# Signalling the last products of a pass tile by tile, so that each output tile is evicted and stored by itself

## The chip, the cores and the metric

The kernel runs on one core of a Trainium2 chip. The metric is the device time of one execution in microseconds (us), as the median of several runs.

## The reference

The input goes through masked attention and then through two feed-forward blocks. The change lies in the second block alone:

```python
def _moe2_ref(x, w_a, w_b, w_out) -> np.ndarray:      # x 1152 x 512, w_a and w_b 512 x 1536, w_out 1536 x 512
    a = x @ w_a
    b = x @ w_b
    return (a * b @ w_out).astype(np.float32)

def reference(**kwargs):
    ...
    attn_out = _attn_ref(**attn_kwargs)               # batch 2, 8 heads, 576 tokens, width 64, top 32 keys
    ...
    x = _moe_ref(x=x, **moe_kwargs)                   # 512 -> 2048 -> 512, with a slope for negative values
    return _moe2_ref(x=x, **moe2_kwargs)
```

## The kernel before, in words

Each engine has its own program, written out in order by hand; the engines meet through semaphores. Attention and the first feed-forward block fill the first 420 us or so. They leave an intermediate of 1152 tokens by 512 in DRAM. The second block then takes it in three passes (`PASSES2`) of 384 tokens (`N2`), that is three tiles of 128 tokens a pass (`TILES2`). Every fp32 operand is held as a high and a low part, so that one product is made of three matmuls.

In a pass, `second_pass(t)` on TensorE loops over 12 slices `f` of 128 of the 1536 hidden columns (`FC2`). For each slice it runs 24 matmuls of 384 columns (`times_w`, L1020 to L1022): 12 make `a` in PSUM bank `f % 2` and 12 make `b` in bank `2 + f % 2`. Behind them comes `times_w_o` for the slice before: for each of the three token tiles `j`, three matmuls of 512 columns (L1033 to L1035) that add to bank `4 + j`. So banks 4, 5 and 6 gather the output of the pass over its 12 slices. After the twelfth slice's `times_w` two calls of `times_w_o` follow each other, for slices 10 and 11; the latter ends the pass.

ScalarE copies `a` out of PSUM (L701) and VectorE multiplies it by `b` (L796); ScalarE makes the high part (L705) and VectorE the low part (L799), and `times_w_o` waits for that. The semaphore `ab_used` rises by 1 with the last matmul of each `times_w_o` and has two uses. L705 waits for it before it overwrites one of two buffers, and ScalarE's eviction of the output waits for it at the end of a pass (L713). That eviction is three copies of 128x512 (L715) from banks 4, 5 and 6 to `o_sb`, each signalling `o2_out`. SyncE waits for each `o2_out` and stores the tile of 256 KB to DRAM (L423). From the second pass on, ScalarE also waits before the eviction until the stores of the pass before have landed (`stored`). At the very end SyncE waits until all nine stores have landed; nothing follows.

The order on the queues around the change: on ScalarE the three evictions stand between L705 of the pass's last slice and L701 of the next pass's first slice. On SyncE the nine stores are its last transfers.

```python
                act.wait_ge(ab_used, t * FC2 + FC2)
                for j in range(TILES2):
                    nc.scalar.activation(o_sb[:, j, :], ps[:, 4 + j, :], ACT.Copy).then_inc(o2_out, 1)
```

Of the kernel before, what the change touches and what calls it, by code (L numbers as in the profile page):

```python
# [12 lines left out]
DC, FC1, FC2 = DM // P, F1 // P, F2 // P  # L13
# [6 lines left out]
TILES2 = N2 // P  # L20
# [27 lines left out]
def attention_ffn(nc, qT, kT, v, w_in, w_out, alpha, w_a, w_b, w_o, out):  # L48
# [5 lines left out]
    with ctx:  # L54
# [79 lines left out]
        def sem(name):  # L134
            return ctx.enter_context(nc.semaphore(name))
# [59 lines left out]
        abhi_done = sem("abhi_done")  # L195
        ablo_done = sem("ablo_done")
        ab_used = sem("ab_used")
        o2_out = sem("o2_out")
        stored = sem("stored")
        block = ctx.enter_context(nc.Block())  # L200
# [90 lines left out]
        def w2_place(c):  # L291
            return W2_ORDER.index(c) + 1
# [229 lines left out]
        def _(act):  # L522
# [151 lines left out]
            def hi_of_w2(c):  # L674
                raw, hi, _ = w2_chunk(c)
                act.wait_ge(w2_in[c], 16)
                nc.scalar.activation(hi, raw, ACT.Copy).then_inc(w2hi_done, 1)

            def hi_of_y(t, k, bank):
                act.wait_ge(y_turned, t * DC + k + 1)  # L680
                nc.scalar.activation(y_parts[t % 2][:, 0, k, :], ps[:, bank, 0:N2], ACT.Copy).then_inc(yhi_done, 1)
# [16 lines left out]
            def second_pass(t):  # L698
                for f in range(FC2):
                    act.wait_ge(a_full, t * FC2 + f + 1)  # L700
                    nc.scalar.activation(a_sb[:, f % 2, :], ps[:, f % 2, 0:N2], ACT.Copy).then_inc(a_out, 1)  # L701
                    act.wait_ge(ab_done, t * FC2 + f + 1)
                    if f >= 2:
                        act.wait_ge(ab_used, t * FC2 + f - 1)
                    nc.scalar.activation(ab_hi[:, f % 2, :], ab[:, f % 2, :], ACT.Copy).then_inc(abhi_done, 1)  # L705
                    if t == 0:
                        for c in W2_BESIDE.get(f, []):
                            hi_of_w2(c)
                    if t < PASSES2 - 1 and 5 <= f < 5 + DC:
                        hi_of_y(t + 1, f - 5, U)  # L710
                if t:
                    act.wait_ge(stored, t * 16 * TILES2)
                act.wait_ge(ab_used, t * FC2 + FC2)  # L713
                for j in range(TILES2):
                    nc.scalar.activation(o_sb[:, j, :], ps[:, 4 + j, :], ACT.Copy).then_inc(o2_out, 1)  # L715

            for t in range(PASSES2):
                second_pass(t)
# [93 lines left out]
        def _(pe):  # L812
# [212 lines left out]
            def times_w_o(t, f):  # L1025
                pe.wait_ge(ablo_done, t * FC2 + f + 1)
                if t == 0 and f == 0:
                    pe.wait_ge(acc_out, TILES)
                if t == 0 and f % 2 == 0:
                    pe.wait_ge(w2lo_done, w2_place(WAB + f // 2))  # L1030
                for j in range(TILES2):
                    rows = slice(j * P, (j + 1) * P)
                    nc.tensor.matmul(ps[:, 4 + j, :], ab_hi[:, f % 2, rows], wo2[:, 1, f, :], start=(f == 0), stop=False)  # L1033
                    nc.tensor.matmul(ps[:, 4 + j, :], ab_hi[:, f % 2, rows], wo2[:, 0, f, :], start=False, stop=False)  # L1034
                    done = nc.tensor.matmul(ps[:, 4 + j, :], ab_lo[:, f % 2, rows], wo2[:, 1, f, :],  # L1035
                                            start=False, stop=(f == FC2 - 1))
                done.then_inc(ab_used, 1)

            def second_pass(t):
                for f in range(FC2):  # L1040
                    for which in range(2):
                        if t == 0 and f % (FC2 // 2) == 0:
                            pe.wait_ge(w2lo_done, w2_place(f // (FC2 // 2) * 2 * DC + which * DC + DC - 1))
                        times_w((a_full, b_full)[which], 2 * which + f % 2, which, t, f)
                    if f:
                        times_w_o(t, f - 1)
                    if t < PASSES2 - 1 and 5 <= f < 5 + DC:
                        turn_y(t + 1, f - 5, U)
                times_w_o(t, FC2 - 1)
# [40 lines left out]
```

## Time and profile before

| | us |
|---|---|
| median of 3 runs | 650.07 |
| lowest and highest of them | 649.85, 651.4 |
| the profiled execution's own time | 651.94 |
| its span, from the first to the last instruction | 650.2 |
| TensorE busy in the span | 610.3 (94%) |
| VectorE, ScalarE, GpSimd busy | 424.1, 350.8, 286.6 |

The profile is one execution, 1.87 us above the median of the other runs; 1.74 us of its time lie around the span. PE is TensorE's matmuls, PEld its weight loads, DVE VectorE, ACT ScalarE, POOL GpSimd and SPq the transfers that SyncE issues. In the timeline a row gives start, duration, engine, line and operation. TensorE's matmuls overlap each other there, so that the distance of two starts tells what one costs, and not the duration.

### The profile page before, as it was taken

How to read it: one execution, taken by the hardware profiler on the slowest of the kernel's cores; microseconds unless marked ns; L12 is line 12 of the kernel's file. 1: busy time of each engine (PE TensorE's matmuls, PEld its weight loads, DVE VectorE, ACT ScalarE, POOL GpSimd, SP SyncE). 2: the span in 40 equal slices, each digit the busy share in tenths (PEclk: the TensorE clock that was granted, in tenths of full speed). 3: DMA queues.
4: the chain of work that ended last, by engine and by line, in shares of the span. 5: the costliest groups of instructions: out<-in, count | busy, mean ns of one | idle time of the engine just before them, and what ended most of it. 6: DMA issues, size and time to landing. Idle time of an engine off the chain costs nothing.

```text
span 650.2 us, 10854 instructions
## 1 busy us (share of the span) xinstructions
PE 610.3 (94%) x4176; PEld 506.1 (78%) x4176; DVE 424.1 (65%) x847; ACT 350.8 (54%) x630; POOL 286.6 (44%) x281
## 2 busy tenths in 40 slices
PE   6688689999988999999998999999999999999997
PEld 5555566677766788878776878899999999999996
DVE  5999999999999899999999006564321122212111
ACT  3889876678877777777776543453222112121111
POOL 0446677759999897788868660000000000000000
PEclk9997889999999999999999999999999999999999
DMA  8998941342203432133340342730011000010001
GB/s 274 382 375 302 322 175 33 107 143 77 79 22 105 141 86 81 58 96 112 114 131 21 110 170 81 267 123 1 1 49 49 0 1 1 0 49 1 1 1 48
DMA packets 30930, 68.06 MB, mean 105 GB/s; under 512 B 2720, under 2 KB 7328, under 8 KB 30752
## 3 DMA queue, kind: packets, MB, share of 16 engines
q1 hardware_dynamic: 30880, 67.38, 30.5%
q8 instruction: 33, 0.54, 0.3%
q14 instruction: 17, 0.14, 0.1%
HBM read 53.22 MB, written 14.16 MB: 104 GB/s over the span
## 4 chain that ended last, share of the span: by engine, by line
PE 59%; DVE 30%; POOL 6%; issue 3%; ACT 1%; DMA 0%; ACTq 0%; SPq 0%; POOLq 0%
DVE top L736 16%; DVE work L744 14%; PE ps L1022 8%; PE ps L1020 8%; PE ps L1021 8%; PE ps L949 4%; PE ps L1034 4%; PE ps L1035 4%; PE ps L1033 4%; PE ps L913 3%; PE ps L915 3%; PE ps L914 3%; PE ps L883 2%; PE ps L848 2%; PE ps L952 2%
## 5 line engine op out<-in xcount | busy, mean ns | idle before, releaser
L736 DVE MAX8 top<-work 128x8 f32<-128x576 f32 x216 | 152.2, 747 | 0.0
L796 DVE TENSOR_TENSOR ab<-ps,a_sb 128x384 f32<-128x384 f32 x36 | 20.1, 558 | 134.3 <-PE ps L1022 134.3
L744 DVE MATCH_REPLACE8 work<-top,work 128x576 f32<-128x576 f32 x144 | 106.0, 744 | 0.0
L457 POOL TENSOR_TENSOR p_sb<-s_sb,p_sb 128x576 f32<-128x576 f32 x72 | 101.9, 1428 | 6.0 <-ACT p_sb L564 6.0
L1020 PE MATMUL ps<-y_parts,wab 128*128 128x384 f32 x288 | 97.2, 338 | 0.0
L1022 PE MATMUL ps<-y_parts,wab 128*128 128x384 f32 x288 | 96.6, 336 | 0.0
L1021 PE MATMUL ps<-y_parts,wab 128*128 128x384 f32 x288 | 96.4, 335 | 0.0
L570 ACT ACTIVATE p_sb<-p_sb,neg_max 128x576 f32<-128x576 f32 x72 | 56.1, 779 | 47.7 <-POOL p_sb L457 47.6
L913 PE MATMUL ps<-win_hi,xT_parts 128*128 128x512 f32 x144 | 60.4, 419 | 6.6 <-POOL xT_parts L474 4.4
L564 ACT ACTIVATE p_sb<-s_sb,kth_big 128x576 f32<-128x576 f32 x72 | 55.1, 784 | 19.0 <-POOL neg_max L452 19.0
L705 ACT ACTIVATE ab_hi<-ab 128x384 fp32r<-128x384 f32 x36 | 18.9, 525 | 78.0 <-DVE ab L796 78.0
L701 ACT ACTIVATE a_sb<-ps 128x384 f32<-128x384 f32 x36 | 17.7, 492 | 76.8 <-PE ps L1022 76.8
L915 PE MATMUL ps<-win_hi,xT_parts 128*128 128x512 f32 x144 | 57.6, 400 | 0.0
L914 PE MATMUL ps<-win_lo,xT_parts 128*128 128x512 f32 x144 | 57.1, 397 | 0.0
L736 DVE MAX8 top<-s_sb 128x8 f32<-128x576 f32 x72 | 50.7, 746 | 7.8 <-ACT s_sb L549 7.8
L1020 PEld LDWEIGHTS ps<-y_parts,wab 128*128 128x128 f32 x288 | 54.1, 188 | 1.1
L1021 PEld LDWEIGHTS ps<-y_parts,wab 128*128 128x128 f32 x288 | 54.1, 188 | 1.1
L1022 PEld LDWEIGHTS ps<-y_parts,wab 128*128 128x128 f32 x288 | 54.0, 188 | 0.0
L744 DVE MATCH_REPLACE8 work<-top,s_sb 128x576 f32<-128x576 f32 x72 | 53.0, 745 | 0.0
L480 POOL TENSOR_TENSOR neg<-neg,alpha_sb 128x512 f32<-128x512 f32 x32 | 41.2, 1288 | 20.5 <-ACT neg L609 20.4
L862 PE MATMUL ps<-ident,p_sb 128*128 128x128 f32 x288 | 45.8, 283 | 3.5 <-ACT pT L581 3.5
L952 PE MATMUL ps<-wout_hi,g_parts 128*128 128x512 f32 x108 | 44.9, 416 | 1.6 <-POOL g_parts L487 1.6
(96 smaller groups left out, 1355.6 us busy)
## 6 DMA issues: line engine op xcount, KB each, us to landing
v_sb<-in_v SPq DMA_DIRECT2D x36, 320.0 KB, 2.9
s_dram<-keep_sb SPq DMA_DIRECT2D x16, 576.0 KB, 4.8
s_sb<-s_dram SPq DMA_DIRECT2D x16, 576.0 KB, 3.8
k_sb<-in_kT SPq DMA_DIRECT2D x23, 288.0 KB, 4.1
win_raw<-in_w_in SPq DMA_DIRECT2D x4, 1024.0 KB, 8.7
wout_raw<-in_w_out SPq DMA_DIRECT2D x4, 1024.0 KB, 6.3
wab_raw<-in_w_a SPq DMA_DIRECT2D x8, 384.0 KB, 3.9
wab_raw<-in_w_b SPq DMA_DIRECT2D x8, 384.0 KB, 6.0
```

Source lines behind the costliest of these rows:

```text
L457: nc.gpsimd.tensor_tensor(p_sb[:, chain.par, c, :], s_sb[:, chain.slot, c, :], p_sb[:, chain.par, c, :], ALU.subtract).then_inc(masked, 1)
L564: nc.scalar.activation(p_sb[:, pair.par, c, :], s_sb[:, pair.slot, c, :], ACT.Relu, bias=kth_big[:, pair.bound, c:c + 1], scale=-BIG).then ...
L570: nc.scalar.activation(p_sb[:, pair.par, c, :], p_sb[:, pair.par, c, :], ACT.Exp, bias=neg_max[:, pair.bound, c:c + 1], scale=SCALE, accum ...
L736: largest = nc.vector.max(top32[:, pair.par, c, 8 * r:8 * r + 8], work[:, c, :] if r else s_sb[:, pair.slot, c, :])
L744: nc.vector.match_replace(work[:, c, :], top32[:, pair.par, c, 8 * r:8 * r + 8], work[:, c, :] if r else s_sb[:, pair.slot, c, :], -3.0e38)\
L913: nc.tensor.matmul(ps[:, U, :], xT_hi[:, k, :], win_hi[:, k, cols], start=(k == 0), stop=False)
L914: nc.tensor.matmul(ps[:, U, :], xT_hi[:, k, :], win_lo[:, k, cols], start=False, stop=False)
L915: done = nc.tensor.matmul(ps[:, U, :], xT_lo[:, k, :], win_hi[:, k, cols], start=False, stop=(k == DC - 1))
L952: nc.tensor.matmul(ps[:, ACC, :], g_hi[:, n, :], wout_hi[:, f, :], start=(f == 0), stop=False)
L1020: nc.tensor.matmul(ps[:, bank, 0:N2], hi, y_hi[:, k, :], start=(k == 0), stop=False)
L1021: nc.tensor.matmul(ps[:, bank, 0:N2], hi, y_lo[:, k, :], start=False, stop=False)
L1022: done = nc.tensor.matmul(ps[:, bank, 0:N2], lo, y_hi[:, k, :], start=False, stop=(k == DC - 1))
```

## The change

The last `times_w_o` of a pass (slice 11) no longer signals once, through `ab_used`, but three times through a new semaphore `o_full`: with the last of the three matmuls of each token tile. ScalarE waits for one count of it before each of the three evictions, where it waited once before all of them. `ab_used` now counts the other 11 slices of a pass alone, and the number for which L705 (L706 now) waits is adapted. No matmul, eviction or store is added, taken out, or put elsewhere in an engine's order.

```diff
+        o_full = sem("o_full")
...
                     if f >= 2:
-                        act.wait_ge(ab_used, t * FC2 + f - 1)
+                        act.wait_ge(ab_used, t * (FC2 - 1) + f - 1)
...
                 if t:
                     act.wait_ge(stored, t * 16 * TILES2)
-                act.wait_ge(ab_used, t * FC2 + FC2)
                 for j in range(TILES2):
+                    act.wait_ge(o_full, t * TILES2 + j + 1)
                     nc.scalar.activation(o_sb[:, j, :], ps[:, 4 + j, :], ACT.Copy).then_inc(o2_out, 1)
...
                     done = nc.tensor.matmul(ps[:, 4 + j, :], ab_lo[:, f % 2, rows], wo2[:, 1, f, :],
                                             start=False, stop=(f == FC2 - 1))
-                done.then_inc(ab_used, 1)
+                    if f == FC2 - 1:
+                        done.then_inc(o_full, 1)
+                if f < FC2 - 1:
+                    done.then_inc(ab_used, 1)
```

ScalarE's order at the end of the second pass, with its waits, is this before (`o_sb` is the output tile in SBUF, `ps` PSUM, `a_sb` and `ab_hi` are the copy of `a` and the high part of the product):

```order
L701 ACTIVATE a_sb<-ps 128x384 [waits a_full]
L705 ACTIVATE ab_hi<-ab 128x384 [waits ab_used,ab_done]
L715 ACTIVATE o_sb<-ps 128x512 [waits ab_used,stored]
L715 ACTIVATE o_sb<-ps 128x512 x2
L701 ACTIVATE a_sb<-ps 128x384 [waits a_full]
```

And this in the changed kernel, at the same place:

```order
L702 ACTIVATE a_sb<-ps 128x384 [waits a_full]
L706 ACTIVATE ab_hi<-ab 128x384 [waits ab_used,ab_done]
L716 ACTIVATE o_sb<-ps 128x512 [waits o_full,stored]
L716 ACTIVATE o_sb<-ps 128x512 [waits o_full] x2
L702 ACTIVATE a_sb<-ps 128x384 [waits a_full]
```

The rows stand in the same order; the first eviction waits for `o_full` where it waited for `ab_used`, and the other two have a wait of their own.

## Rows read from the trace of the kernel before

**Rows 1.** The page, busy time of each engine, with its share of the span.

```profile
PE 610.3 (94%) x4176; PEld 506.1 (78%) x4176; DVE 424.1 (65%) x847; ACT 350.8 (54%) x630; POOL 286.6 (44%) x281
```

**Rows 2.** The chain that ended last, its end: start us, us, what.

```profile
645.39 0.24 PE ps L1035
...
645.71 0.60 ACT o_sb L715
...
646.80 0.49 ACT o_sb L715
```

**Rows 3.** The stretch of the third pass by engine, and TensorE's wait in the second block.

```profile
568.00:645.70 77.70, 77.62 (x407) 72.04 (x405) 13.43 (x25) 13.79 (x27) 0.00 (x0) 1.00 0.03 11
...
PEld ps L1033 <- DVE ab_lo L799: 0.5, 3, 0.2
```

**Rows 4.** Timeline, TensorE: the last matmul of each token tile of the last pass.

```profile
643.85 0.40 PE L1035 MATMUL ps<-wo,ab_lo 128*128 128x512 f32 x1
...
644.54 0.39 PE L1035 MATMUL ps<-wo,ab_lo 128*128 128x512 f32 x1
...
645.23 0.39 PE L1035 MATMUL ps<-wo,ab_lo 128*128 128x512 f32 x1
```

**Rows 5.** Timeline, the last pass's evictions and stores: all three, then first and last.

```profile
645.71 1.57 ACT L715 ACTIVATE o_sb<-ps 128x512 f32<-128x512 f32 x3 [3.10 <-PE ps L1035]
...
646.68 0.60 ACT L715 ACTIVATE o_sb<-ps 128x512 f32<-128x512 f32 x1
...
646.34 0.33 SPq L423 DMA_DIRECT2D out<-o_sb  x1
...
647.31 0.34 SPq L423 DMA_DIRECT2D out<-o_sb  x1
```

**Rows 6.** The first and the last store of the last pass, alone: issue and landing.

```profile
L423 SPq DMA_DIRECT2D out<-o_sb x1: 333/333/333, 646.3 to 646.3; - x1
...
DMA to landing us min/median/max: 2.0/2.0/2.0
...
L423 SPq DMA_DIRECT2D out<-o_sb x1: 338/338/338, 647.3 to 647.3; - x1
...
DMA to landing us min/median/max: 2.4/2.4/2.4
```

**Rows 7.** The stretches behind the last matmul; last two columns: DMA share, GB/s.

```profile
646.60:647.10 0.50, 0.00 (x0) 0.00 (x0) 0.00 (x0) 0.50 (x2) 0.00 (x0) 1.00 0.00 0
647.10:647.80 0.70, 0.00 (x0) 0.00 (x0) 0.00 (x0) 0.19 (x1) 0.00 (x0) 1.00 0.91 342
...
648.50:649.20 0.70, 0.00 (x0) 0.00 (x0) 0.00 (x0) 0.00 (x0) 0.00 (x0) 0.50 1.02 383
649.20:649.30 0.10, 0.00 (x0) 0.00 (x0) 0.00 (x0) 0.00 (x0) 0.00 (x0) 0.50 0.37 123
```

**Rows 8.** The DMA queue's own waits: in total, times, longest.

```profile
SPq L54 <- DMA out<-o_sb: 2.1, 1, 2.1
```

**Rows 9.** Timeline, TensorE, around a signal of `ab_used` (at the second row).

```profile
636.65 0.40 PE L1034 MATMUL ps<-wo,ab_hi 128*128 128x512 f32 x1
636.88 0.39 PE L1035 MATMUL ps<-wo,ab_lo 128*128 128x512 f32 x1
637.12 0.33 PE L1020 MATMUL ps<-y_parts,wab 128*128 128x384 f32 x1
...
638.35 0.33 PE L1021 MATMUL ps<-y_parts,wab 128*128 128x384 f32 x1
```

**Rows 10.** Timeline, the boundary between the first and the second pass.

```profile
493.80 0.33 PE L1020 MATMUL ps<-y_parts,wab 128*128 128x384 f32 x1
...
494.00 1.57 ACT L715 ACTIVATE o_sb<-ps 128x512 f32<-128x512 f32 x3 [3.04 <-PE ps L1035]
...
495.04 0.33 PE L1021 MATMUL ps<-y_parts,wab 128*128 128x384 f32 x1
...
496.11 0.49 ACT L701 ACTIVATE a_sb<-ps 128x384 f32<-128x384 f32 x1 [0.53 <-PE ps L1022]
```

## The prediction

> **What bounds the kernel now.** I read the busy times first, for the engine that could be the bound; then the chain of work that ended last, for what stands at its end; then the timeline of the last 7 us, since the change touches only what follows a pass's last matmuls; and last the boundary between two passes, to see whether the change can also bring something inside the kernel.
>
> TensorE is busy for 94% of the span [rows 1]. In the second block it is practically never idle: in the third pass it is busy for 77.62 of 77.70 us, and in all three passes its weight loads wait three times, 0.5 us together, before the products of a pass's last slice [rows 3]. So up to the last matmul of the last pass the time is the sum of the matmuls, and whatever ScalarE does beside them costs nothing. After that matmul the chain leaves TensorE and runs over ScalarE's evictions [rows 2]; behind the last of them comes a store, and SyncE's wait of 2.1 us until it has landed [rows 8]. That tail is what the change can move. Its parts in the trace of before:
>
> - The last matmul of each token tile starts at 643.85, 644.54 and 645.23 and is about 0.39 long, so the tiles are through at 644.25, 644.93 and 645.62 [rows 4].
> - The first eviction starts at 645.71, the third at 646.68, and that lasts 0.60, to 647.28 [rows 5]. All three have waited for the third tile.
> - The first store goes out at 646.34, the third at 647.31 [rows 5]. The first lands 2.0 us after its issue, the third 2.4 us [rows 6], so at 649.7.
> - The span ends at 650.2, some 0.5 us after the landing.
>
> **The three signals of the last products.** No matmul is added: the last pass's matmuls end at 645.62 as before, if a signal costs TensorE nothing. The row for that is the pitch around a signal that is there already: the matmul that signals `ab_used` starts at 636.88, the one before it 0.23 earlier and the one after it 0.24 later [rows 9]. I take 0 for each of the two signals more per pass, six in all. From above I bound one by a whole matmul's duration, 0.39, as if TensorE had to run each one to its end before the next; from below by nothing, since a signal can't make a matmul shorter. The value of 0 is that of the nearest row.
>
> The Trainium skill speaks against this change here: "TensorE: Matmul & The Clock Gate", section "The cost: per-tile semaphore tail", advises a single increment on the last matmul, since increments serialize at about 26 ns each. By an estimate from that figure two increments more make the last signal 0.05 us later, and the sum below would be 0.05 smaller. No row here shows 26 ns: the pitch of 0.24 behind a signal against 0.23 before it leaves room for 10.
>
> **The evictions.** ScalarE is idle for 3.10 us before the first of them [rows 5], so that it is free when the first tile is through. Releases run 0.09 us behind the end of the matmul (645.62 to 645.71). The evictions of tiles 0 and 1 then start at about 644.34 and 645.02 and last 0.60 each, to 644.94 and 645.62: both are over when tile 2 is through, since the tiles come 0.69 apart. The third starts at 645.71, the place of the first one before, and ends at 646.31 instead of 647.28: **0.97 us earlier**. The single eviction's full 0.60 stands in this sum; that three back to back come at a pitch of 0.49 no longer helps, and costs nothing, as 0.60 is under 0.69.
>
> **The stores.** They go out 0.03 us behind each eviction, at about 644.97, 645.65 and 646.34. The third is 0.97 earlier than at 647.31. Beyond that it finds the DMA engines in another state. Before, the three were issued within 0.97 us, and the engines were full from about 647.16 to 649.24 at some 380 GB/s [rows 7]: 786 KB in 2.08 us, 0.69 us a store. The third had to wait for the bytes of the other two, which is how I read its landing of 2.4 against 2.0 for the first. Now a store is issued every 0.69 us, just as long as its bytes take: the third's bytes begin about 0.82 after its issue (646.34 to 647.16 in the trace of before), at 647.16, when those of the second, begun at 646.47, have just ended. So I give it the landing of the first, 2.0, nearest because that too found the engines empty: **0.4 us more**. The bounds are 0 (2.4 stays) and 0.8 (it falls as much again, since the first store too had two behind it that shared its engines). Landing then at 648.3 instead of 649.7; SyncE's last steps of 0.5 us stay behind it.
>
> **The pass boundaries.** The six evictions of the first two passes move too, and their stores with them. Nothing is gained or lost there: the next work of ScalarE, L701 of the next pass, starts at 496.11 for TensorE's sake, 0.53 after the evictions are over [rows 10]. That slack of 0.53 becomes 1.5. The new waits stand only before the evictions, and the third is released when all three were before, so nothing behind them on ScalarE starts later. TensorE waits for none of this: its first eight matmuls of that pass start over 1.24 us beside the evictions (493.80 to 495.04), and the same eight over 1.23 in a stretch without any (637.12 to 638.35) [rows 9, 10]. That also prices an eviction beside matmuls into other banks, which now happens within the last products: 0. The wait for `stored` in the second and third pass is for stores about 76 us old (three passes' evictions from 494.00 to 645.71 [rows 5, 10]), and cost nothing. The other number for `ab_used` is the same point of TensorE's order: 0.
>
> **The sum.** 0.97 + 0.4 = 1.37 us. The profiled execution took 651.94, so 650.6 by its own scale; that execution lies 1.87 above the median of the runs, and the tail is no longer or shorter for that. From the median: 650.07 - 1.37 = **648.7 us**, 0.21% less. About 0.3%, or 1.95 us, is what a measurement of this kernel can tell from no change, so the likeliest case counts as no change: below 648.1 would be faster, above 652.0 slower.
>
> **Rivals.**
>
> 1. *The landing doesn't shrink.* The third store still takes 2.4 us, because its time is mostly not one of waiting for bytes. For it: the landing rises by only 0.4 from the first to the third, though the third's bytes should by their rate begin 0.42 later than 0.82 behind its issue (two stores of 0.69 less 0.97), which agrees with queueing; against it stands just that agreement. The time would be 650.07 - 0.97 = 649.1. The Trainium skill, "DMA: Bandwidth & Descriptors", section "Anatomy of one DMA — SWDGE (gpsimd) path", puts a fixed 2.0 us plus bytes at 436 GB/s on one transfer from GpSimd; by an estimate from that a store of 256 KB alone would take 2.6, and the gain would be 0.8, for 649.3. The first store's 2.0 contradicts it for SyncE's transfers here. Chance 14%.
> 2. *The end doesn't move.* The span's end hangs on something that isn't on the shown chain, or the first two stores' receipts hold up the third. Then 650.1. Against it: SyncE's last wait is for this store [rows 8]. Chance 6%.
> 3. *The signals stall TensorE, and it gets slower.* If a matmul that signals has to be through before the next one starts, its overlap is lost. By the distance of duration and pitch that is 0.39 - 0.23 = 0.16 us each, six times 1.0: 649.7, still a gain. At the upper bound of 0.39 each it is 2.3 us for six, against 1.37 gained: **651.0, slower**. It decides the sign from 0.23 a signal on, and passes 0.3% only at 0.55 each. For it: nowhere in the block does TensorE signal in the middle of a group of three tiles. Against it: after 36 signals of `ab_used` and 72 of `a_full` and `b_full` the pitch is that of [rows 9]. Chance 5%, over half of it on the side of 649.7.
> 4. *Over 0.3% faster.* The sum has no term for it: beyond 1.37, the other bound of the landing brings 0.4 (648.3), and the rest would be scatter; three runs spread over 1.55 us. Chance 11%.
>
> **How the numbers follow.** My forecast has the remaining 64%. The range goes from 648.0 (the landing's other bound, 648.3, less the 0.2 between the median and the fastest run) to 650.1 (rival 2), and leaves out rival 4's far part and rival 3's worse half. Faster 12%: rival 4 and a little of the forecast's scatter. Slower 4%: rival 3's extreme, and scatter like the run of 651.4. Within 0.3%: 84%.
>
> **What the profile after should show.** Right: evictions at about 644.3, 645.0 and 645.7, as three rows with gaps; stores 0.69 apart; the last one issued 0.7 us behind the end of the last matmul (1.7 before) and landing in 2.0; the span's end 3.2 us behind the last matmul's end, where it was 4.6; DMA activity spread from about 645.8 to 647.9 without a gap. Wrong: a pitch over 0.24 between the matmuls of L1036 and L1034 in the last nine; the last store's landing at 2.4 or over; evictions that start later than 0.1 behind their tile; or a first `times_w` of a pass that starts later against the last product than 0.23.

## The result and the profile after

| | before | after |
|---|---|---|
| median of 20 runs each, us | 649.78 | 648.44 |
| lowest and highest, us | 649.09, 651.5 | 647.65, 650.39 |
| ratio, with its 95% interval | | 0.9978 (0.9970 to 0.9986) |
| profiled execution, us | 651.94 | 648.23 |
| its span, us | 650.2 | 646.4 |
| tail: span's end less the last matmul's end, us | 4.58 | 3.10 |

By the ratio the change takes 1.43 us off 649.78, with an interval from 0.9 to 1.95. The forecast was 1.37 us less, inside the 0.3% that count as no change. The median of the changed kernel is 648.44, where 648.7 was forecast from the 650.07 of three runs; in 20 runs the median of before is 649.78.

The tail is the sharpest measure here. It takes the last matmul's start plus its 0.39, and the span is printed to 0.1 us, so that two tails that differ by less than 0.1 us count as level. Each tail comes from one profiled execution; before and the three kernels below that end as it does have tails from 4.54 to 4.58. Single runs of one kernel differ by up to 2.7 us, so that a difference of 0.1 or 0.5 us can only be read in the tail.

TensorE's last matmul of each tile in the last pass of the changed kernel, with the evictions and stores beside them (timeline; to be read against [rows 4, 5]):

```profile
641.53 0.40 PE L1036 MATMUL ps<-wo,ab_lo 128*128 128x512 f32 x1
...
642.02 1.91 ACT L716 ACTIVATE o_sb<-ps 128x512 f32<-128x512 f32 x3 [1.73 <-PE ps L1036]
...
642.22 0.39 PE L1036 MATMUL ps<-wo,ab_lo 128*128 128x512 f32 x1
...
642.65 1.64 SPq L424 DMA_DIRECT2D out<-o_sb  x3
...
642.91 0.39 PE L1036 MATMUL ps<-wo,ab_lo 128*128 128x512 f32 x1
```

The last matmul ends at 643.30. The first eviction starts 0.09 behind the first tile's end (641.93), while TensorE still has six matmuls to finish. Three evictions now take 1.91 us together, where they took 1.57 in a row: each waits for its own tile (they start at 642.02, 642.65 and 643.33, and the tiles end at 641.93, 642.61 and 643.30). The stores start at 642.65, 0.65 before the last matmul's end; before, the first one started 0.72 behind it.

The chain's end (start, us, what), against [rows 2]:

```profile
643.07 0.24 PE ps L1036
643.31 0.02 issue
643.33 0.60 ACT o_sb L716
```

One eviction of 0.60 is left on the chain, and it starts 0.03 behind the matmul instead of 0.09. SyncE's last wait and the last store alone, against [rows 8] and [rows 6]:

```profile
SPq L54 <- DMA out<-o_sb: 1.7, 1, 1.7
```

```profile
L424 SPq DMA_DIRECT2D out<-o_sb x1: 332/332/332, 644.0 to 644.0; - x1
...
DMA to landing us min/median/max: 2.1/2.1/2.1
```

The third store goes out at 643.96, 0.66 behind the last matmul's end (1.69 before, so 1.03 earlier), and SyncE then waits 1.7 instead of 2.1. That is 1.4 of the 1.48 us by which the tail is shorter; the rest lies in the last steps and in rounding. The DMA engines' share of the time and GB/s (last two columns) in stretches of the changed kernel:

```profile
643.30:644.00 0.70, 0.00 (x0) 0.00 (x0) 0.00 (x0) 0.60 (x1) 0.00 (x0) 1.00 0.74 275
644.00:644.70 0.70, 0.00 (x0) 0.00 (x0) 0.00 (x0) 0.00 (x0) 0.00 (x0) 1.00 1.04 386
644.70:645.40 0.70, 0.00 (x0) 0.00 (x0) 0.00 (x0) 0.00 (x0) 0.00 (x0) 1.00 1.02 383
645.40:645.60 0.20, 0.00 (x0) 0.00 (x0) 0.00 (x0) 0.00 (x0) 0.00 (x0) 1.00 0.74 277
```

The bytes still run without a gap for some 2.1 us at 380 GB/s, as in [rows 7]. They begin at about 643.46, which is 0.16 behind the last matmul's end instead of 1.54 (647.16 before). Both times that is 0.82 behind the first store's issue.

The boundary between the first and the second pass (timeline, ScalarE; against [rows 10]):

```profile
490.31 1.98 ACT L716 ACTIVATE o_sb<-ps 128x512 f32<-128x512 f32 x3 [1.67 <-PE ps L1036]
493.80 0.49 ACT L702 ACTIVATE a_sb<-ps 128x384 f32<-128x384 f32 x1 [1.50 <-PE ps L1023]
```

ScalarE's slack before the next pass went from 0.53 to 1.50 us and gained nothing. The second block is as long as before. Its first and last copy of `a` are these, first in the kernel before (count, duration in ns, first and last start in us):

```profile
L701 ACT ACTIVATE a_sb<-ps x36: 472/492/495, 419.6 to 639.4; 128x384 f32<-128x384 f32 x36
```

and in the changed one:

```profile
L702 ACT ACTIVATE a_sb<-ps x36: 472/492/493, 417.3 to 637.1; 128x384 f32<-128x384 f32 x36
```

That is 219.8 us both times. The spans differ by 3.8 us, and only 1.5 of that is the change: the other 2.3 were there before the second block began, in a part of the program that the diff doesn't touch. The profiled execution of before took 651.94, longer than any of its 20 runs (649.09 to 651.5). So comparing the two spans alone would give two and a half times the true effect.

### The profile page after: what moved, and what is told of

It reads as the page before. It is cut to its first block, busy times and chain, and to the rows that moved or that the text cites. A ratio compares the mean times of both kernels' runs of the same rounds, so it can differ in the third digit from the quotient of the medians.

```text
span 646.4 us, 10854 instructions
## 1 busy us (share of the span) xinstructions
PE 609.6 (94%) x4176; PEld 505.0 (78%) x4176; DVE 424.0 (66%) x847; ACT 350.8 (54%) x630; POOL 286.6 (44%) x281
## 4 chain that ended last, share of the span: by engine, by line
PE 59%; DVE 28%; POOL 7%; issue 3%; ACT 2%; DMA 0%; SPq 0%; ACTq 0%; POOLq 0%
DVE top L737 14%; DVE work L745 13%; PE ps L1023 8%; PE ps L1021 8%; PE ps L1022 8%; PE ps L950 4%; PE ps L1035 4%; PE ps L1036 4%; PE ps L1034 4%; PE ps L914 3%; PE ps L916 3%; PE ps L915 3%; PE ps L884 2%; PE ps L849 2%; PE ps L863 2%
## 5 line engine op out<-in xcount | busy, mean ns | idle before, releaser
L1021 PE MATMUL ps<-y_parts,wab 128*128 128x384 f32 x288 | 97.2, 338 | 0.0
L1023 PE MATMUL ps<-y_parts,wab 128*128 128x384 f32 x288 | 96.6, 336 | 0.0
L706 ACT ACTIVATE ab_hi<-ab 128x384 fp32r<-128x384 f32 x36 | 18.9, 525 | 78.0 <-DVE ab L797 78.0
L1021 PEld LDWEIGHTS ps<-y_parts,wab 128*128 128x128 f32 x288 | 54.1, 188 | 1.1
L1023 PEld LDWEIGHTS ps<-y_parts,wab 128*128 128x128 f32 x288 | 54.0, 188 | 0.0
```

The lines of the kernel that those rows point to most:

```text
L1021: nc.tensor.matmul(ps[:, bank, 0:N2], hi, y_hi[:, k, :], start=(k == 0), stop=False)
L1023: done = nc.tensor.matmul(ps[:, bank, 0:N2], lo, y_hi[:, k, :], start=False, stop=(k == DC - 1))
```

## Experiments

All kernels with their times and tails:

| kernel | time, us | ratio to before, 95% interval | tail, us |
|---|---|---|---|
| before | 649.78 | | 4.58 |
| the change | 648.44 | 0.9978 (0.9970 to 0.9986) | 3.10 |
| last_only | 648.56 | 0.9982 (0.9972 to 0.9993) | 3.17 |
| first_two | 649.71 | 1.0002 (0.9991 to 1.0012) | 4.55 |
| signals_only | 649.64 | 0.9997 (0.9986 to 1.0008) | 4.56 |
| stores_held | 650.02 | 1.0002 (0.9990 to 1.0014) | 4.45 |
| lone_store | 648.88 | 0.9998 (0.9988 to 1.0007) | 4.19 |
| signal_each | 649.73 | 1.0003 (0.9989 to 1.0017) | 4.54 |
| halves | 648.33 | 0.9986 (0.9975 to 0.9998) | 3.67 |
| halves_outer | 648.72 | 0.9980 (0.9966 to 0.9995) | 3.29 |
| halves_first | 648.39 | 0.9979 (0.9967 to 0.9991) | 3.26 |

Times of different kernels were taken beside different runs of before (medians from 649.41 to 649.93), so the ratios are what to compare. No row of the table is a change by more than 0.3% that its interval confirms; where two kernels differ by tenths of a microsecond, the tail has to tell. In `lone_store` part of the output is missing: it is there to measure one store, and is no candidate.

**Which pass brings it.** Two complements of the change, each from the changed kernel. In `last_only`:

```diff
-                    act.wait_ge(o_full, t * TILES2 + j + 1)
+                    act.wait_ge(o_full, t * TILES2 + (j + 1 if t == PASSES2 - 1 else TILES2))
```

> Tile by tile in the last pass alone; in the first two passes the evictions wait for all three tiles again. Tail means the span's end less the end of the last matmul: 4.6 us before, 3.1 with the whole change. Theory (only the last pass's tail counts): tail 3.1, the whole gain of 1.4 us against before. Rival (the two inner boundaries give part of it): the tail is 3.1, but the second block up to its last matmul is longer than with the whole change, and part of the 1.4 is missing.

And `first_two` with the opposite condition:

```diff
-                    act.wait_ge(o_full, t * TILES2 + j + 1)
+                    act.wait_ge(o_full, t * TILES2 + (j + 1 if t < PASSES2 - 1 else TILES2))
```

> The complement: tile by tile in the first two passes, the last pass's evictions wait for all three tiles. Theory: tail 4.6, no gain over before within 0.3 us. Rival (inner boundaries): a gain of up to 1 us with a tail of 4.6.

In `last_only` SyncE's last wait is that of the change:

```profile
SPq L54 <- DMA out<-o_sb: 1.7, 1, 1.7
```

In `first_two` the evictions are those of before (timeline), and so is the queue's wait:

```profile
643.44 1.57 ACT L716 ACTIVATE o_sb<-ps 128x512 f32<-128x512 f32 x3 [3.10 <-PE ps L1036]
```

```profile
SPq L54 <- DMA out<-o_sb: 2.1, 1, 2.1
```

The last pass alone has a tail of 3.17 us and a ratio clear of 1; the first two alone have 4.55 and a ratio of 1.0002. From the first to the last copy of `a` they take 219.8 and 219.7 us (417.7 to 637.5, 417.4 to 637.1), as before. The ratio of `first_two` alone would still allow a gain of 0.6 us; the tail and this stretch don't. So the whole gain is one of the last pass, and the rival of the inner boundaries falls.

**What the signals cost.** In `signals_only` TensorE signals as in the change and ScalarE waits for all three tiles:

```diff
-                    act.wait_ge(o_full, t * TILES2 + j + 1)
+                    act.wait_ge(o_full, t * TILES2 + (j + 1 if False else TILES2))
```

> TensorE signals each token tile's last matmul as in the change, but ScalarE waits for all three before the first eviction, in every pass. Theory (signals are free): tail 4.6, the pitch of the last nine matmuls 0.23, time as before. Rival (signals stall TensorE, 0.16 to 0.39 us each): the last nine matmuls take 0.3 to 0.8 us more, the time is 1.0 to 2.3 us above before.

The tail is 4.56 and the ratio 0.9997: no price. Its last nine matmuls start from 640.80 to 642.65, eight steps in 1.85 us, and the last nine of before from 643.39 to 645.23 in 1.84. The first eviction starts 0.09 behind the last tile's end (643.04 to 643.13), as in before: the last of three signals comes no later than a single one. To see a price if there is one, `signal_each` adds an increment to the first two of each three matmuls of the second block (from the kernel before, here for one of four places); the third one still signals only where a group ends. So it isn't quite every matmul that signals, as the expectation has it, but the 792 are counted rightly:

```diff
-                    nc.tensor.matmul(ps[:, bank, 0:N2], hi, y_hi[:, k, :], start=(k == 0), stop=False)
+                    nc.tensor.matmul(ps[:, bank, 0:N2], hi, y_hi[:, k, :], start=(k == 0), stop=False)\
+                      .then_inc(extra[t], 1)
```

> The kernel before, with every matmul of the second block signalling: two of each three get an increment of a semaphore that nobody waits for, 792 more in all. Theory (a signal costs TensorE nothing): pitches stay 0.17 and 0.23 us, time within 0.3 us of before. Rival (a signalling matmul has to end before the next starts): 792 times 0.16, some 127 us more. Rival in between (increments delay each other by some 26 ns, the Trainium skill's figure, an estimate): 21 us more if they hold up the stream, nothing visible if they run beside it, since a matmul takes 170 ns or more.

TensorE's timeline there, where each of L1021, L1023, L1036 and L1038 signals:

```profile
602.20 0.33 PE L1023 MATMUL ps<-y_parts,wab 128*128 128x384 f32 x1
602.37 0.33 PE L1025 MATMUL ps<-y_parts,wab 128*128 128x384 f32 x1
602.55 0.39 PE L1036 MATMUL ps<-wo,ab_hi 128*128 128x512 f32 x1
602.78 0.40 PE L1038 MATMUL ps<-wo,ab_hi 128*128 128x512 f32 x1
603.01 0.40 PE L1040 MATMUL ps<-wo,ab_lo 128*128 128x512 f32 x1
```

The pitch is 0.17 to 0.18 and 0.23 as ever, and the second block takes 219.8 us (418.5 to 638.3) with nearly all of the 792 increments within that stretch. A difference of 0.2 us would show there, so by this estimate one costs the stream under 0.3 ns. The Trainium skill's 26 ns for each increment ("TensorE: Matmul & The Clock Gate", section "The cost: per-tile semaphore tail") is told of packed tiles whose ends crowd together. Here ends lie 170 ns or more apart, and neither the stream nor the last tile shows it: in `signal_each` the first eviction starts 0.10 behind the last matmul's end, where it was 0.09.

**Early evictions or early stores.** In `stores_held`, from the changed kernel, SyncE issues nothing before the third eviction is done:

```diff
-                    sp.wait_ge(o2_out, t * TILES2 + j + 1)
+                    sp.wait_ge(o2_out, t * TILES2 + TILES2)
```

> The whole change on TensorE and ScalarE, but SyncE issues no store of a pass before its third eviction is done. The third eviction still ends 0.97 us earlier than before, and the stores go out 0.33 apart, the third some 1.35 us behind the last matmul's end (1.7 before). Theory (the bytes of three stores queue on full DMA engines, 2.1 us from the first byte): the first store is issued where it was before, so its bytes run as before and the tail is again 4.5 to 4.6: the whole gain is gone although the evictions are early. Rival (a store takes its 2.4 us from its own issue, no queue): tail 4.2.

The evictions are those of the change, and the three issues take 1.29 us in a row (timeline, and the queue's waits):

```profile
641.57 1.91 ACT L716 ACTIVATE o_sb<-ps 128x512 f32<-128x512 f32 x3 [1.73 <-PE ps L1036]
...
643.51 1.29 SPq L424 DMA_DIRECT2D out<-o_sb  x3
```

```profile
SPq L54 <- DMA out<-o_sb: 2.1, 1, 2.1
```

The first store starts 0.66 behind the last matmul's end (642.85), nearly where it was before (0.72), and the tail is 4.45: of 1.48 us 0.13 are left, which is close to what a tail can tell, though the last eviction ends 1.03 earlier than before. The first store's 0.06 are part of that. The third store goes out 1.51 behind the last matmul, 0.18 earlier than before; 1.35 was expected, with issues 0.33 apart, but they are 0.37 and 0.48 apart. It then takes 2.5 to land where it took 2.4. That is what a queue of bytes does, but this run alone doesn't exclude the rival: 2.4 from that issue, with the last steps of before, would have made a tail of about 4.4.

**Is it a queue of bytes.** `lone_store` decides that. It is the kernel before without the first two stores of the last pass, so that 256 rows of the output stay unwritten:

```diff
-                for j in range(TILES2):
+                for j in range(TILES2) if t < PASSES2 - 1 else range(TILES2 - 1, TILES2):
...
-            sp.wait_ge(stored, 16 * TOKENS // P)
+            sp.wait_ge(stored, 16 * (TOKENS // P - TILES2 + 1))
```

> The kernel before, with the first two stores of the last pass left out (256 output rows stay unwritten); the third eviction and the third store stay where they are. Theory (the third store queues 0.4 us behind the bytes of the other two): it lands 2.0 us after its issue, tail 4.2. Rival (its 2.4 us are its own): 2.4, tail 4.6. With the queue gone, any landing under 2.0 would show that the first store of three is slowed by those behind it.

The store alone, and SyncE's wait:

```profile
L423 SPq DMA_DIRECT2D out<-o_sb x1: 332/332/332, 644.5 to 644.5; - x1
...
DMA to landing us min/median/max: 2.0/2.0/2.0
```

```profile
SPq L54 <- DMA out<-o_sb: 1.7, 1, 1.7
```

At the same place behind the last matmul (644.51 against 642.81, 1.70) the third store now lands in 2.0 instead of 2.4, and the tail is 4.19, 0.39 shorter. So 0.4 us of the third store's time were its neighbours' bytes. It doesn't go under 2.0: the first of three isn't slowed by those behind it, and the bound of 0.8 that I had given to this term was empty. The ratio of the times, 0.9998 (0.9988 to 1.0007), neither shows nor excludes 0.39 us (0.06%).

**Smaller stores.** `halves` adds to the change that, in the last pass, each tile is evicted and stored in two pieces of 256 columns:

```diff
+        def o_parts(t, j):
+            n = 2 if t == PASSES2 - 1 else 1
+            return [slice(i * DM // n, (i + 1) * DM // n) for i in range(n)]
...
-                    nc.scalar.activation(o_sb[:, j, :], ps[:, 4 + j, :], ACT.Copy).then_inc(o2_out, 1)
+                    for cols in o_parts(t, j):
+                        nc.scalar.activation(o_sb[:, j, cols], ps[:, 4 + j, cols], ACT.Copy).then_inc(o2_out, 1)
...
+                    for cols in o_parts(t, j):
+                        evicted += 1
+                        sp.wait_ge(o2_out, evicted)
+                        sp.dma_start(out[at_row:at_row + P, cols], o_sb[:, j, cols]).then_inc(stored, 16)
```

> The whole change, and in the last pass each tile's eviction and store are cut into two of 256 columns. Theory (the tail is the first byte's start plus 2.1 us of bytes plus the landing, and the last bytes can't start before the last eviction): the first bytes start some 0.25 us earlier, and the last store has 0.35 us of bytes instead of 0.69 behind its issue: tail about 2.8 instead of 3.1. Rival (rows of 1 KB move more slowly, or six issues of 0.33 us on SyncE become the bound, 2.0 us together): tail 3.1 or more.

```profile
641.44 1.98 ACT L724 ACTIVATE o_sb<-ps 128x256 f32<-128x256 f32 x6 [1.73 <-PE ps L1044]
...
641.85 2.79 SPq L431 DMA_DIRECT2D out<-o_sb  x6
```

These timeline rows show the loss: the six evictions are over by 643.42, but SyncE's six issues, each 0.43 to 0.45 us long where it follows another closely and up to 0.50 apart, take from 641.85 to 644.64. The tail is 3.67, worse than the change by 0.57. The rival came true by the issues on SyncE; its other half, slower pieces, is measured below in `halves_outer`. Two kernels with fewer pieces followed. `halves_outer` cuts tiles 0 and 2 (`and j != 1` added to the condition), `halves_first` tile 0 alone (`and j == 0`). The expectation of the first takes 0.43 to 0.46 for the distance of the issues; it is their length, and the distance is 0.37 for the first and 0.48 to 0.50 for the others.

> The whole change, and in the last pass the first and the third tile are cut into two evictions and stores of 256 columns, the second is left whole: five issues on SyncE instead of six. Cutting all three made the tail 3.7 us, since six issues stood 0.43 to 0.46 apart and ended the last one 1.5 us behind the last matmul. Theory (issues are the bound there): with five the last issue stands some 0.9 us behind the last matmul's end, has half the bytes and lands 1.7 to 1.9 us later: tail 2.9 to 3.1, level with the whole change or 0.2 less. Rival (rows of 1 KB move slowly, whatever the issues): tail 3.2 or more.

> The whole change, and in the last pass the first tile alone is cut in two. Theory: the bytes start 0.23 us earlier, and the third store, issued where it is with the whole change, finds free engines and lands in 2.0 instead of 2.1: tail 3.0, 0.1 less than with the whole change, too little for the time to tell. Rival (the slow rows of 1 KB hold up those behind them): tail 3.2 or more.

Neither gains on the change: their tails are 3.29 and 3.26 against 3.10 (and 3.17 in `last_only`), at or above the 3.2 from which on their rival counts; the forecast of 2.9 to 3.1 and of 3.0 was wrong. That they lose by 0.1 to 0.2 is near what a tail can tell. The stretches of `halves_first` (last two columns: DMA share, GB/s) tell how:

```profile
643.20:643.40 0.20, 0.00 (x0) 0.00 (x0) 0.00 (x0) 0.20 (x1) 0.00 (x0) 1.00 1.06 353
643.40:643.60 0.20, 0.00 (x0) 0.00 (x0) 0.00 (x0) 0.20 (x1) 0.00 (x0) 1.00 0.63 200
643.60:643.90 0.30, 0.00 (x0) 0.00 (x0) 0.00 (x0) 0.17 (x1) 0.00 (x0) 1.00 0.94 314
643.90:644.10 0.20, 0.00 (x0) 0.00 (x0) 0.00 (x0) 0.00 (x0) 0.00 (x0) 1.00 0.67 215
644.10:645.40 1.30, 0.00 (x0) 0.00 (x0) 0.00 (x0) 0.00 (x0) 0.00 (x0) 1.00 1.01 380
```

The bytes start a little before the last matmul's end (643.14), 0.2 earlier than with the change. But behind each half store the engines run partly empty (shares of 0.63 and 0.67). The half stores' issues are 0.37 and 0.48 apart, and at 380 GB/s a piece of 128 KB would be over in 0.34 (an estimate). The whole stores behind them then run at 380 GB/s as before.

The pieces are also slower where nothing is missing. At the end of `halves_outer` two of them follow each other with the engines full; this is one stretch there, and then one of the change with the same share:

```profile
645.71:645.81 0.10, 0.00 (x0) 0.00 (x0) 0.00 (x0) 0.00 (x0) 0.00 (x0) 1.00 0.97 338
```

```profile
645.20:645.30 0.10, 0.00 (x0) 0.00 (x0) 0.00 (x0) 0.00 (x0) 0.00 (x0) 1.00 0.97 369
```

From 645.3 to 646.0 the pieces run at 334 GB/s on average. By an estimate from 334 and 380 a tile in two pieces takes 0.78 us of bytes instead of 0.69, so that in `halves_first` 0.1 us goes to slower pieces and the rest of the loss to the dips. Whether a piece is slower for its rows of 1 KB or for its size the runs don't separate.

The time doesn't tell either kernel from the change (0.9979 and 0.9980 against 0.9978). By the tail, no version beats the change.

## Why the prediction was right

**The bound.** Right. The second block takes 219.7 or 219.8 us in all eleven kernels; what ScalarE and SyncE do within it costs nothing.

**The signals.** Taken at 0; `signals_only` and `signal_each` show 0. Both ends of rival 3, 0.16 and 0.39 us a signal, are excluded: the mild one alone would have made `signal_each` 127 us slower.

**The evictions.** 0.97 was taken. The third store goes out 1.03 us earlier. The missing 0.06 is the release: I took the 0.09 of the first eviction for the third one too, and that one starts 0.03 behind its tile. The 0.09 belongs to the first eviction of a pass that also waits for `stored`: it is there in the last pass of before and of the change, while in the first pass, without that wait, it was 0.04 in before (493.96 to 494.00) and in the change (490.27 to 490.31). That the wait for `stored` is the reason isn't tested.

**The stores.** 0.4 was taken, bounds 0 and 0.8. SyncE's wait fell from 2.1 to 1.7. `lone_store` shows that this is queueing and that 2.0 is the floor. Rival 1, that the landing doesn't shrink, falls with it. Rival 2, that the end doesn't move, falls with the tail. The Trainium skill's rule ("DMA: Bandwidth & Descriptors", section "Anatomy of one DMA — SWDGE (gpsimd) path") is given for GpSimd's transfers; the 2.6 us estimated from it for a store alone don't carry over to these stores from SyncE: 2.0 here. In the change itself the landing is 2.1 and not 2.0. The stores go out at 642.65, 643.28 and 643.96, so 0.63 and 0.68 apart, while the bytes of one take 0.69; by this estimate the third's bytes wait 0.07. The prediction had put issues and bytes at exactly level. So the term of 0.4 is up to 0.1 too large, and that of the evictions 0.06 too small; that they nearly cancel is luck, though a small piece of it.

**The pass boundaries.** Right, down to the slack: 1.5 was written and 1.50 came. `first_two` is the proof.

**The sum.** 1.37 forecast; 1.48 in the tail; 1.43 (0.9 to 1.95) by the ratio. Each term was read from a row that had the same instruction in the same state, and each was then measured in a run of its own (`stores_held` and `lone_store`). The forecast time, 648.7, is 0.26 over the measured 648.44, and that is the starting point: the median of three runs lay 0.29 over that of 20. The forecast of no change by the 0.3% bound is also right, and narrowly: the interval of the ratio ends at 0.30%.

Two slips in the prediction's numbers change nothing in this. The range's lower end is given as 648.3 less 0.2, which is 648.1 and not 648.0. And the chance of slower rests in part on rival 3's extreme, which by its own upper bound of 0.39 us a signal comes to 651.0, inside the 0.3%.

**The signs in the profile.** The last issue 0.7 behind the last matmul and bytes without a gap both came. The stores were 0.63 and 0.68 apart, not 0.69, and the last one landed in 2.1, not 2.0. None of the signs of being wrong came. The span's end came 3.1 behind the last matmul, not 3.2.

## What to carry to other kernels

Where a kernel ends on matmuls, evictions and stores, signal and evict each tile as its own products finish: the first store then starts while TensorE still works. The tail is the first store's start, the bytes of all stores, and one landing; evictions that are early gain little if the stores don't start early with them. Don't cut the pieces finer than the queue can issue: with issues 0.48 to 0.50 us apart, a piece of 128 KB (about 0.4 us of bytes at 334 GB/s, an estimate) is over before the next one is there.

## What was not expected

A store's issue on SyncE takes 0.33 us alone and 0.43 to 0.45 where it follows another one at once (`stores_held`, `halves`).

Executions of one kernel differ by more than the change is worth (649.09 to 651.5 for before) although the second block takes 219.7 or 219.8 us in each profile: it starts at 419.6 us in the profile of before and between 416.7 and 418.5 in the other ten, and up to there no edit touches the program. Where the profiles were compared, the scatter lies in the first part of the program; its cause stays open.
